# Four more pair buffers, earlier transposes of the projections, and a Z stage that sums step by step

## The diff under test

It has five parts.

1. Four more buffers `Pt[4]` to `Pt[7]` in `xreg` take the products of the last four tiles, 20 to 23. They wait for the second `o2_ps` alone.
2. On VectorE all remaining products (tiles 19 to 23) now stand ahead of the copy of B. Before, three of them and one `last_rows` stood between that copy and the copies into `ABd`.
3. On TensorE A is transposed right behind the projections and B behind one tile of pairs (T4 is 18 in place of 20), the other six tiles follow.
4. The copies into `P4` behind tiles 19 and 23 (`last_rows(4)`, `last_rows(5)`) go from VectorE to ScalarE, in line with its copies of the tiles.
5. In the Z stage each `total(i)` stands right behind its `products(i)`, and the half-shift step moves one step ahead, on VectorE and on TensorE.

```diff
-T0, T1, T2, T3, T4 = 6, 13, 15, 17, 20
+T0, T1, T2, T3, T4 = 6, 13, 15, 17, 18
...
+        Pt += [xreg[:, i * 512:(i + 1) * 512].rearrange("r (k s) -> r k s", k=16) for i in range(4)]
...
             if t < 4:
                 queue.wait_ge(one["d_t"], 3)
+            elif t < NT - 4:
+                queue.wait_ge(one["p_ps"], t - 3)
             else:
-                queue.wait_ge(one["p_ps"], t - 3)
-            return eng.tensor_tensor(Pt[t % 4], fixed(Ed[:, t], 16), shifted(Ed[:, t], 0, 16), ALU.mult)
+                queue.wait_ge(one["o2_ps"], 2)
+            return eng.tensor_tensor(pair_buffer(t), fixed(Ed[:, t], 16), shifted(Ed[:, t], 0, 16), ALU.mult)
+
+        def pair_buffer(t):
+
+            return Pt[t % 4 if t < NT - 4 else t % 4 + 4]
...
                 for t in range(t0, t1):
                     act.wait_ge(one["p_ps"], t + 1)
                     s.copy(Pm[t], job_ps(t + t // 4)[:]).then_inc(one["p_sb"], 1)
+                    if t % 4 == 3 and t >= NT - 5:
+                        g = t // 4
+                        act.wait_ge(one["p4_zero"], 1)
+                        act.wait_ge(one["q_ps"], g + 1)
+                        s.copy(P4[0:48, 4 * g:4 * g + 4].rearrange("r t n -> r (t n)"), job_ps(5 * g + 4)[0:48, :]).then_inc(one["q4_sb"], 1)
...
-                    if t >= 7 and t % 4 == 3:
+                    if 7 <= t < NT - 4 and t % 4 == 3:
                         last_rows(t // 4 - 1)
...
-            pairs(T2 + 4, T3 + 4)
+            pairs(T2 + 4, NT)
             v_.wait_ge(one["ab_ps"], 2)
             v.tensor_copy(absb[:, 1], ps[6][:, 0:384]).then_inc(one["ab_sb"], 1)
-            pairs(T3 + 4, NT)
             v_.wait_ge(one["abT_ps"], 2)
...
-            products(0)
             for i in range(NFT):
-                if i + 1 < NFT:
-                    products(i + 1)
+                products(i)
                 total(i)
                 if i == 0:
                     half_shift()
-                if i == 1:
                     half_sum()
-                if i == 2:
-                    last_rows(NT // 4 - 1)
...
-            pairs(T3, T4)
             for m in range(2):
+                if m == 1:
+                    pairs(T3, T4)
                 pe.wait_ge(one[["ab_a", "ab_sb"][m]], 1)
...
-                if i == 1:
+                if i == 0:
                     half_shift()
```

More of the change, by code:

```diff
@@ L1195, in pairs @@
                     bank_free(j)
-                    pt = Pt[t % 4].rearrange("r k s -> r (k s)")
+                    pt = pair_buffer(t).rearrange("r k s -> r (k s)")
                     for k in range(4):
```

## The computation

```
for t in range(S):                      # gated linear attention, 32 heads of 40 features, 768 steps
    C = f * C + i * outer(v_t, k_t); n = f * n + i * k_t
    y_t = sigmoid(o_t) * (C @ q_t) / max(|n . q_t|, 1)
x = y as (3072, 320)
logits = x @ phi                        # soft mixture of experts, 32 slots
d = softmax over the tokens; slot_input = d.T @ x
slot_out[e] = relu(slot_input[e] @ w1[e]) @ w2[e]
c = softmax over the slots; x2 = c @ slot_out
out = ((x2 @ w_a) * (x2 @ w_b)) @ w_out
```

## Baseline

| | us |
|---|---|
| median of 3 runs | 278.94 |
| lowest, highest | 278.02, 280.15 |
| time of the profiled execution | 279.06 |
| its span | 277.3 |
| TensorE busy | 247.5 (89%) |
| VectorE busy | 181.4 (65%) |
| ScalarE busy | 87.5 (32%) |
| mean granted TensorE clock | 0.993 |

### One profiled run, no edit

One profiled execution on the slowest core, in us unless ns is written; L12 is line 12 of the kernel. 1 busy time (PEld: TensorE's weight loads), 2 busy tenths in 40 slices (PEclk: granted clock), 3 DMA queues, 4 the chain that ended last, 5 costly groups with the idle time before them and its releaser, 6 DMA issues.

```text
span 277.3 us, 7971 instructions
## 1 busy us (share of the span) xinstructions
PE 247.5 (89%) x3264; PEld 205.3 (74%) x3264; DVE 181.4 (65%) x460; ACT 87.5 (32%) x143; POOL 65.4 (24%) x100
## 2 busy tenths in 40 slices
PE   0459989789897999999899998999699999999995
PEld 0448888678786998988579445666456679999995
DVE  6972778848685778887459324646958877444550
ACT  3568601212222132233151033534400023434341
POOL 9412152414241434266301313310000000000000
PEclk9999999999999999999999999999899999999999
DMA  7968999999999877501999999940000001222222
GB/s 237 354 154 292 249 236 245 264 267 285 249 298 258 214 208 203 163 3 20 401 415 420 426 420 448 396 191 0 2 0 0 0 2 47 95 93 74 95 83 87
DMA packets 22436, 54.73 MB, mean 197 GB/s; under 512 B 4000, under 2 KB 14400, under 8 KB 21248
## 3 DMA queue, kind: packets, MB, share of 16 engines
q1 hardware_dynamic: 18320, 50.24, 54.1%
q10 hardware_dynamic: 4080, 3.98, 5.8%
HBM read 49.99 MB, written 4.23 MB: 196 GB/s over the span
## 4 chain that ended last, share of the span: by engine, by line
PE 71%; DVE 17%; DMA 4%; issue 3%; SPq 2%; ACT 1%; DVEq 0%
PE ps L982 61%; DVE attn L742 4%; PE ps L1198 4%; DMA attn<-kk 4%; PE ps L1073 3%; PE ps L1079 2%; DVE attn L754 1%; SPq L435 1%; DVE attn L755 1%; DVE xreg L768 1%; PE ps L1204 1%; DMA xTreg<-ig 1%; DVE attn L725 1%; ACT freg L607 1%; DVE xTreg L698 1%
## 5 line engine op out<-in xcount | busy, mean ns | idle before, releaser
L982 PE MATMUL ps<-attn 128*64 128x41 f32 (+3 forms) x2016 | 89.5, 248 | 8.4 <-issue 3.0
L982 PEld LDWEIGHTS ps<-attn 128*64 128x64 f32 (+1 forms) x2016 | 83.1, 136 | 16.3 <-issue 7.5
L501 POOL TENSOR_TENSOR attn<-attn 128x160 f32<-128x160 f32 x48 | 21.1, 460 | 74.1 <-issue 55.4
L742 DVE SCALAR_TENSOR_TENSOR attn<-attn,small,ps 128x41 f32<-128x41 f32 x176 | 30.9, 249 | 4.4 <-PE ps L982 4.4
L982 PE MATMUL ps<-woreg,tlow 128*128 128x320 f32 x96 | 28.2, 457 | 2.5 <-DVE tlow L932 2.5
L982 PE MATMUL ps<-Whr,Phr 128*128 128x320 f32 x96 | 30.0, 313 | 0.0
L982 PE MATMUL ps<-Whr,Plr 128*128 128x320 f32 x96 | 29.7, 309 | 0.0
L982 PE MATMUL ps<-Wlr,Phr 128*128 128x320 f32 x96 | 29.6, 309 | 0.0
L585 ACT COPY xTreg<-ps 128x512 f32<-128x512 f32 x22 | 12.7, 588 | 53.4 <-PE ps L1073 53.4
L982 PEld LDWEIGHTS ps<-woreg,tlow 128*128 128x128 f32 x96 | 18.5, 200 | 11.9 <-DVE tlow L932 4.6
L725 DVE TENSOR_TENSOR attn<-ps,attn 128x512 f32<-128x512 f32 x24 | 16.5, 688 | 10.5 <-issue 5.7
(11 more groups left out here) (161 smaller groups left out, 343.1 us busy)
## 6 DMA issues: line engine op xcount, KB each, us to landing
attn<-kk SPq DMA_DIRECT2D x24, 416.0 KB, 7.7
front<-w SPq DMA_DIRECT2D x10, 512.0 KB, 9.9
tail<-w SPq DMA_DIRECT2D x10, 512.0 KB, 8.4
xTreg<-w SPq DMA_DIRECT2D x4, 1280.0 KB, 14.0
xreg<-og SPq DMA_DIRECT2D x4, 960.0 KB, 7.4
xreg<-w SPq DMA_DIRECT2D x3, 1280.0 KB, 12.1
front<-wab SPq DMA_DIRECT2D x1, 3840.0 KB, 15.8
out<-tlow SPq DMA_DIRECT2D x24, 160.0 KB, 1.8
```

Of the source, the lines that this page charges most:

```text
L501: last = g.tensor_tensor(ksb[n % 2][:, c, 0:HU * D].rearrange("r (h e) -> r h e", h=HU), knb[n % 3][:, c], last_col[:, c].unsqueeze(2).to_ ...
L742: last = v.scalar_tensor_tensor(out=C[:, cc + 1, p], in0=C[:, cc, p], scalar=dcy[:, 2 * u + p, cc:cc + 1], in1=pUv[:, p, c, 0:VW], op0=ALU ...
L982: return t_.matmul(o_, l_, r_, start=start, stop=stop)
```

## Measured

The kernel now needs 1.5% less time.

| | before | changed |
|---|---|---|
| median, us | 278.84 (4 runs) | 274.40 (4 runs) |
| lowest, highest | 278.02, 280.15 | 273.64, 275.17 |
| profiled execution: time, span | 279.06, 277.3 | 274.15, 272.4 |
| TensorE, VectorE busy in it | 247.5, 181.4 | 244.9, 181.3 |
| mean granted clock in it | 0.993 | 1.000 |

The ratio is 0.9854, 95% interval 0.9806 to 0.9902; forecast were 275.0 us and 1.4%. A second series of 6 runs of the changed kernel (after_again) gave 274.43 us and the ratio 0.9887 (0.9846 to 0.9929), so the gain lies between 0.7 and 1.9%.

The account below looks back on a forecast made before the run. TensorE was taken as the bound, except where VectorE's late sum holds up the Z stage. An earlier start (2.06 us) plus the kept clock (1.84) gave 3.90 off 279.06, 275.16; median forecast 275.0 us, range 274.2 to 277.0.

Parts of the forecast that it names:

- The start of the Z stage: TensorE's first product of the Z stage was to start at 195.84 in place of 197.90, 2.06 us earlier.
- The term for the clock: Early Z stage: with TensorE's idle gap gone the clock stays up, gaining 1.84 us, with 0 as the other bound.
- the Z stage's own term: Within the Z stage: steps of 1.9 us on VectorE against 2.17 on TensorE, so TensorE stays the bound; cost 0.
- What bounds the kernel, and the gap: TensorE bounds the tail except entering the Z stage, where it idles 2.46 us for VectorE's first sum.
- The entry on VectorE: Ahead of the Z stage: five products fit before B's copy, and the first sum comes at 194.81, not 197.84.
- The entry on TensorE and ScalarE: Ahead of the Z stage: TensorE's queue, through ScalarE's copies, releases the stage at 195.84; bounds 195.3 and 196.2.
- (a): Rival at the Z stage: the start comes earlier but the clock falls anyway; 276.8 us, chance 0.11.
- (b): Rival at the entry: ScalarE binds more or the gap is not closed; gain 2 to 3 us, chance 0.12.
- (c): Rival at the entry: slower, as the five products don't fit ahead of B's copy; 279.9 us, chance 0.04.
- (d): Rival in the Z stage: VectorE becomes its bound with steps of 2.3 us; 276.5 us, chance 0.05.

Follow-up runs that it names:

- the spared run: The kernel before run once more without any edit; its trace had no clock fall in the Z stage; median 278.44 us, ratio 1.0026.
- abd_first: The changed kernel with ScalarE's copies into `ABd` ahead of its copy of tile 17; 273.80 and 275.11 us, ratios 0.9819 and 0.9890 to the kernel before.
- three_more_products: The changed kernel with three more unread products on VectorE ahead of its copy of B; 275.36 us, ratio 0.9894 to the kernel before.
- the three parts taken away here: Parts 2, 3 and 5, each left out of the changed kernel by itself; 274.86, 275.19 and 276.17 us.
- filled_gap: The kernel before with 22 unread transposes of the identity on TensorE just ahead of the Z stage; 277.56 us, ratio 1.0005.
- new_z_order_alone: The kernel before with part 5 of the change alone; 276.00 us, ratio 0.9935.

## Review

### Why the prediction was right, and where it wasn't

The start of the Z stage was right in its working. The term for the clock was not, and that the sum came out near the measured difference is in part luck: the clock's term was 0.7 us too large, the Z stage's own term was 0.7 us too small, and the trace that both were worked out from happened to hold a fall.

- **What bounds the kernel, and the gap.** Right. The gap was VectorE's late first sum, and it is gone.
- **The entry on VectorE.** The copies into `ABd` were forecast 1.34 us behind P and came at 1.35. The cover ahead of B's copy was 0.72 us, forecast 0.6. The first sum was forecast 4.34 us behind P and came at 4.49: it waited 0.10 us for its own second product, where I had taken 0.03 from the earlier trace rows, and the products began 2.47 us behind P, forecast 2.40. That cost nothing, as TensorE came later.
- **The entry on TensorE and ScalarE.** Start at 5.37 us behind P forecast, 5.32 measured; the last job with shift 16 at 4.93 forecast, 4.89 measured. The wait for tile 18's copy came as forecast. One link didn't hold: the last job was to wait for tile 21's copy, which was forecast to end 4.87 behind P. It ended at 4.75, and from tile 20 on TensorE went by its own queue. The copy into `P4` on ScalarE took 0.48, near the lower bound. The idle time left was 0.39 us, forecast 0.3.
- **The clock.** Right in its direction, wrong in two ways. The step "the low clock costs 1.84 us" was mis-sized: it measures 1.17 us in the kernel before, and the other 0.7 us are step 1's late sum and the slower groups behind waits, which I hadn't seen since the low clock hid them. The change removes them too, so the sum of both terms, 3.90 us, still met the 4.01 us by which the two tails differ. And the fall isn't certain: the same 2.46 us were followed by one in one trace of the kernel before and by none in the other. The Trainium skill ("TensorE: Matmul & The Clock Gate", section "Part 1: The HAM clock gate") says that the moment of judgement runs free of the program. The two traces agree with that, but they don't show the reason. Against the spared run the change is worth 2.84 us. How often a run is spared can't be read off the mean clock, which counts falls in attention too. An estimate: 63 of 81 runs (78%) of the kernel before have a fall somewhere, and 20 of 68 (29%) where nothing long stands ahead of the Z stage. If falls elsewhere come equally often in both, about 69% of the runs have one in the Z stage, since 1 - 0.71 x 0.31 = 0.78. The gain over many runs is then 2.84 + 0.69 x 1.17 = 3.6 us. The first comparison shows 4.4 (278.84 - 274.40), which holds scatter ahead of P in it; the ratio of the second series makes it 3.1 of 278.4 us.
- **The Z stage itself.** Right that no wait for `z_sb` came later in it. What I had put at nothing is a gain of 0.7 us at the full clock.
- **Rivals.** (a) didn't occur in the changed kernel's traces. (b) is there in a small size: ScalarE has no idle time in the entry and costs TensorE 0.39 us, and abd_first takes that away. In size the 2.84 us against the spared run lie within the 2 to 3 us of (b), though the gap was closed; the low clock in the first trace is what brought the difference to 4.01. (c) didn't occur, but three_more_products shows that its mechanism works. (d) didn't occur.

### What to carry to other kernels

A gap of TensorE ahead of a long stage has to be priced with what comes behind it: its length, the low clock in many runs, and the waits that the low clock hides. So read a second execution before a term is called the clock's. When several engines hand a job round in order, pricing one edit alone shows little; the three parts taken away here were worth 0.3 to 0.9 us each, and the whole change 2.8, because the next engine's queue covered part of each one. And where the runs scatter by 2 us, measure from a fixed point in the trace: two executions with the same clock behind it agreed there to 0.01 us.

### What the runs showed of the hardware that was not expected

- The same idle stretch of TensorE, 2.46 us, was followed by the low clock in one execution and by the full clock in another. By the mean clock (below 0.996), runs of the kernels with 2.46 us or more ahead of the Z stage had a fall in 72 of 93, with 1.48 us in 5 of 12, with 0.77 us or less in 20 of 68; the last are falls elsewhere as far as traces exist (at 57, 58 and 87 us, in attention).
- The length of an idle stretch alone didn't decide. The five falls in attention came behind stretches of 1.39, 1.40, 1.67, 1.89 and 2.22 us. A stretch of 1.60 us at 85 us in the kernel before, one of 1.49 at 57 us in filled_gap and the 1.48 us ahead of the Z stage in new_z_order_alone were followed by none.
- Transposes of the identity, with no data behind them, kept the clock up: with 22 of them in 2.57 us in the stretch, 3 of 12 runs had a fall, as against 63 of 81 without.
- A fall lasted between 3 and 4 us in each trace, and took 1.70 us of full-speed time by the granted clock of the windows. In the Z stage it cost 1.17 us where the sum of the next step was late anyway, and 1.70 where nothing was late.
